# Attention on one core: the split of a tile's turned exponentials, done by one operation over both PSUM banks on ScalarE and VectorE

**Profile.** How to read it: one execution, slowest core, us unless ns; L and a number is a source line. 1 busy time by engine, 2 the same in 40 slices (tenths; PEclk the granted TensorE clock), 3 DMA queues, 4 the chain that set the end, 5 groups by cost and what they waited for, 6 DMA issues and landing times.

```text
span 738.5 us, 12159 instructions
## 1 busy us (share of the span) xinstructions
PE 705.9 (96%) x4225; PEld 647.6 (88%) x4225; DVE 460.8 (62%) x869; ACT 416.5 (56%) x804; POOL 170.1 (23%) x379
## 2 busy tenths in 40 slices
PE   5999999999899998999999999999999999899997
PEld 4899999999788897999999999999999998688885
DVE  2999988999788888553243334223233235399995
ACT  2988888889777787553233324223223233377782
POOL 6545545445644421003000000000000001112201
PEclk9999999999999999999999999999999997899999
DMA  4132120217020001451121126111112123499992
GB/s 150 33 97 71 38 87 23 87 51 229 23 87 23 22 23 50 149 171 56 32 86 44 43 86 228 58 58 58 58 58 86 55 103 132 139 299 380 350 378 77
DMA packets 43873, 78.97 MB, mean 107 GB/s; under 512 B 3993, under 2 KB 22433, under 8 KB 43808
## 3 DMA queue, kind: packets, MB, share of 16 engines
q1 hardware_dynamic: 41680, 74.26, 30.1%
q0 software_dynamic: 1280, 3.65, 1.4%
q10 hardware_dynamic: 848, 0.22, 0.1%
HBM read 63.99 MB, written 8.39 MB: 98 GB/s over the span
## 4 chain that ended last, share of the span: by engine, by line
PE 61%; DVE 1%; issue 1%; ACT 1%; DMA 1%; POOL 0%; POOLq 0%; ACTq 0%; DVEq 0%
PE psum L577 27%; PE psum L597 14%; PE psum L713 6%; PE psum L753 6%; PE psum L615 2%; PE psum L503 1%; PE psum L489 1%; PE psum L730 1%; PE psum L607 1%; DMA x_g<-y_rows,gather_row 1%; PE psum L690 1%; PE psum L519 0%; PE psum L479 0%; PE psum L480 0%; DVE w_split L1041 0%
## 5 line engine op out<-in xcount | busy, mean ns | idle before, releaser
L577 PE MATMUL psum<-xt_hi,w_split 128*128 128x384 f32 x768 | 204.8, 337 | 0.6 <-DVE tokens L1027 0.6
L577 PEld LDWEIGHTS psum<-xt_hi,w_split 128*128 128x128 f32 x768 | 139.5, 188 | 2.3 <-DVE tokens L1027 0.9
L1041 DVE TENSOR_TENSOR w_split<-weight_raw,w_split 128x1024 fp32r<-128x1024 f32 x100 | 118.8, 1220 | 23.2 <-ACT w_split L829 23.0
L577 PE MATMUL psum<-xt_lo,w_split 128*128 128x384 f32 x384 | 128.5, 335 | 0.0
L1111 DVE TENSOR_TENSOR act_raw<-silu,psum 128x384 f32<-128x384 f32 x48 | 26.6, 554 | 146.1 <-PE psum L577 146.1
L829 ACT CAST w_split<-weight_raw 128x1024 fp32r<-128x1024 f32 x100 | 102.3, 1052 | 10.9 <-DMA weight_raw<-in_moe_w_dram 9.7
L797 ACT CAST et_hi<-psum 128x384 fp32r<-128x384 f32 x192 | 88.8, 488 | 34.2 <-PE psum L489 33.5
L1008 DVE CUSTOM_DVE_ANT_0 masked<-psum,penalty 128x768 f32<-128x768 f32 x96 | 91.3, 951 | 22.5 <-issue 12.1
L1017 DVE TENSOR_TENSOR et_lo<-psum,et_hi 128x384 fp32r<-128x384 f32 x192 | 97.0, 545 | 1.1 <-ACT et_hi L797 0.9
L804 ACT ACTIVATE exps<-masked,row_bias 128x768 f32<-128x768 f32 x96 | 91.2, 950 | 9.1 <-DVE row_bias L1008 8.7
L489 PE MATMUL psum<-ident,exps 128*128 128x128 f32 x576 | 92.0, 273 | 2.7 <-ACT exps L804 1.9
(11 more groups left out here) (148 smaller groups left out, 1148.6 us busy)
## 6 DMA issues: line engine op xcount, KB each, us to landing
weight_raw<-in_moe_w_dram SPq DMA_DIRECT2D x64, 512.0 KB, 5.7
q_lh<-q_hl SPq DMA_DIRECT2D x32, 192.0 KB, 2.9
weight_raw<-in_moe_w_gate_dram SPq DMA_DIRECT2D x12, 512.0 KB, 3.5
weight_raw<-in_moe_w_val_dram SPq DMA_DIRECT2D x12, 512.0 KB, 3.6
weight_raw<-in_moe_w_out_dram SPq DMA_DIRECT2D x12, 512.0 KB, 3.7
v_raw<-in_v_dram SPq DMA_DIRECT2D x8, 384.0 KB, 4.9
y_rows<-tokens SPq DMA_DIRECT2D x12, 256.0 KB, 2.8
out_dram<-tokens SPq DMA_DIRECT2D x12, 256.0 KB, 2.9
```

What stands on the lines that cost most here:

```text
L577: m = pe.matmul(psum[:, bank, 0:HALF], wt[:, i % SLOTS, w], x[b][:, kk, cols], start=(n == 0), stop=(n == 3 * KD - 1))
L1041: dve.tensor_tensor(w_lo[:, i % SLOTS], weight_raw[:, i % STAGES], w_hi[:, i % SLOTS].bitcast(f32), ALU.subtract).then_inc(s_lo)
```

**Timings so far.**

| What | Before |
| --- | --- |
| Time, median of 3 runs | 737.85 us |
| Profiled execution, its own time | 740.31 us |
| Span of its profile | 738.5 us |
| TensorE matmul (PE) busy | 705.9 us, 96% |
| VectorE (DVE) busy | 460.8 us, 62% |
| ScalarE (ACT) busy | 416.5 us, 56% |
| Chain of waits, share of PE | 61% |
| Casts of the halves, L797 | 192 of 488 ns |
| Subtractions of the halves, L1017 | 192 of 545 ns |

**Computes.**

```python
B, H, S, D = 2, 8, 768, 64                       # q, k, v; proj is 64 x 6
q_bucket = sum(((q @ proj) > 0) * powers)        # k_bucket likewise
scores = where(q_bucket[..., :, None] == k_bucket[..., None, :], (q @ k.T) / sqrt(D), -1e9)
attn = exp(scores - max(scores))
attn = attn / (sum(attn) + 1e-9)
x = attn @ v                                     # tokens 1536 x 512
...                                              # _moe_ref, _moe2_ref
```

**Change tried.** The cast and the subtraction each take both banks in one operation. The semaphores count units where they counted halves: the cast waits for both turns, the subtraction for the whole cast, and the next unit's first turn for the whole subtraction. The turns themselves stay two, each with its own signal.

```diff
         def transpose_exps(u, half):
             if half == 0:
                 pe.wait_ge(s_exp, u + 1)
-            if u >= 1:
-                pe.wait_ge(s_et_lo, 2 * (u - 1) + half + 1)
+            if u >= 1 and half == 0:
+                pe.wait_ge(s_et_lo, u)
...
-                pe.wait_ge(s_et_lo, 2 * (g * GROUP + GROUP))
+                pe.wait_ge(s_et_lo, g * GROUP + GROUP)
...
-        def split_hi(u, half):
+        def split_hi(u):
             g, jj = divmod(u, GROUP)
-            act.wait_ge(s_et, 2 * u + half + 1)
-            if g >= 2 and half == 0:
+            act.wait_ge(s_et, 2 * u + 2)
+            if g >= 2:
                 act.wait_ge(s_pv, g - 1)
-            act.copy(et_hi[:, g % 2, half * HB:(half + 1) * HB, jj * P:(jj + 1) * P],
-                     et_ps[:, half, 0:HALF].rearrange("p (i n) -> p i n", i=HB)).then_inc(s_et_hi)
+            act.copy(et_hi[:, g % 2, :, jj * P:(jj + 1) * P].rearrange("p (b i) n -> p b i n", b=2),
+                     et_ps[:, :, 0:HALF].rearrange("p b (i n) -> p b i n", i=HB)).then_inc(s_et_hi)
...
-        def split_lo(u, half):
+        def split_lo(u):
             g, jj = divmod(u, GROUP)
-            dst = (slice(None), g % 2, slice(half * HB, (half + 1) * HB), slice(jj * P, (jj + 1) * P))
-            dve.wait_ge(s_et_hi, 2 * u + half + 1)
-            dve.tensor_tensor(et_lo[dst], et_ps[:, half, 0:HALF].rearrange("p (i n) -> p i n", i=HB),
-                              et_hi[dst].bitcast(f32), ALU.subtract).then_inc(s_et_lo)
+            dst = (slice(None), g % 2, slice(None), slice(jj * P, (jj + 1) * P))
+            dve.wait_ge(s_et_hi, u + 1)
+            dve.tensor_tensor(et_lo[dst].rearrange("p (b i) n -> p b i n", b=2),
+                              et_ps[:, :, 0:HALF].rearrange("p b (i n) -> p b i n", i=HB),
+                              et_hi[dst].bitcast(f32).rearrange("p (b i) n -> p b i n", b=2),
+                              ALU.subtract).then_inc(s_et_lo)
...
-                split_hi(u - 2, 0)
-                split_hi(u - 2, 1)
+                split_hi(u - 2)
...
-                split_lo(u - 2, 0)
-                split_lo(u - 2, 1)
+                split_lo(u - 2)
```

**Estimate beforehand.** TensorE was taken to bound attention at 2.83 us a unit; a serial loop of 3.17 us would add 0.34 x 95 = 32 us, late starts perhaps 4: 737.85 + 36 = 774 us, range 760 to 790.

**Outcome.** New time over old: 1.045, so slower.

The kernel after takes 770.83 us (median of four runs, 768.95 to 774.03) against 738.15 us before: a ratio of 1.045, 95% interval 1.0409 to 1.0492, or 33 us more. Its profiled execution took 772.01 us, with a span of 770.2 us.

The account below looks back on a forecast made before the run.

Parts of the forecast that it names:

- TensorE bounds attention: Attention stage, before the change: TensorE sets the pace at 2.83 us a unit over 95 units.
- the loop would become the bound: Attention, through the one pair of banks: turns, cast, subtraction and next turn run serially, mean 3.17 us a unit.
- the saving per operation: Casts on ScalarE, subtractions on VectorE: merging removes half an operation's fixed cost, less than 0.1 us a unit.
- The terms of the sum: One unit's loop in attention: turns 1.15 us, cast about 0.87, subtraction about 0.97, plus hand-overs, 3.22 us in all.
- the three hand-overs: Between engines in the loop: 0.04 us before the cast, about 0.07 before the subtraction, 0.12 to TensorE.
- The loop with a group between its turns: Units with one other group of transposes between TensorE's two turns, five in six: 3.22 us.
- Late starts behind other work: Casts or subtractions starting late behind other work on their engines: perhaps 4 us added in total.
- a sixth of 0.33: Units without a group of transposes between their turns, the other one in six: loop 0.33 us shorter.
- TensorE could not fill the wait: TensorE in attention: its order is fixed, so it cannot fill the wait with other work.
- later stages only shift: Stages after attention: they only shift; no further cost was given.

**Why the prediction was right, and where its sizes were off.**

The main cause of the outcome is the lost overlap in the loop through the one pair of banks. Before, the cast of the first half ran beside the turn of the second (in 95 of 96 units), its subtraction mostly beside the cast of the second (65), and the next unit's first turn had only the first half's subtraction to wait for. After, both turns, the cast, the subtraction and the next turn run strictly one after another, in about 3.14 us, where a unit took 2.83 us on average before. The number that shows it: with the half operations kept and only the waits of the change put in, the kernel took 780.21 us against 737.62 us. The wide operations themselves gave back 9.4 us of that.

- The prediction said that TensorE bounds attention with 2.83 us a unit and that the loop would become the bound with 3.17 us. The mean measured was 3.145 us, and TensorE's weight loads for the turns stood idle 45.7 us, where it had been 9.8 us.
- It said that the saving per operation would be below 0.1 us a unit, too small to matter. With both operations wide instead of halved under the same waits, 9.4 us were saved over 96 units, 0.098 us each. That was right, and the reason is in the traces: two neighbouring halves pass in 0.86 and 1.02 us, so a wide operation of 0.80 or 0.96 us takes only 0.06 us away on either engine.
- The terms of the sum: turns 1.15 us predicted and 1.17 measured; cast 0.87 and 0.80; subtraction 0.97 and 0.96; the three hand-overs 0.23 and 0.21 together. The loop with a group between its turns was to take 3.22 us and took 3.14 us. The one mis-sized term is the cast, worth 0.07 x 95 = 7 us. It was read from a pair of halves.
- Late starts behind other work were put at 4 us, with no row behind that number. The measured terms give 3.14 us less a sixth of 0.33, 3.085 us; the mean is 3.145 us, and 0.06 x 95 = 6 us remain for them. Read directly, the subtraction began on average 0.086 us after the cast's end (median 0.032) and the next turn 0.177 us after the subtraction's (median 0.147), which is 0.08 us a unit more than usual, or 8 us. Attention's split also began 1.6 us later, which the sum left out. These errors partly cancel: that 774 us lay so near 770.83 is in part luck.
- That TensorE could not fill the wait, as its program is in order, is borne out by moving work: with everything that stood between the two turns put behind both, the change took 753.61 us, 17 us less, with the same operations and waits.
- That later stages only shift held to 0.1 us (447.7 and 447.6 us from the last subtraction to the end).

The reasoning on the way was too simple in one respect, which the forecast did not need but the experiments showed. I compared a loop with a mean period and took anything below 2.83 us as free. By that rule the wide cast alone should have taken 738 to 748 us, and it took 754.97 us; the wide subtraction alone took 750.65 us. The traces show that the units of a head are unequal. This is the time from a unit's first turn to the next unit's, the median over the heads:

| Unit of the head | 1 | 2 | 3 | 4 | 5 | 6 |
| --- | --- | --- | --- | --- | --- | --- |
| before, us | 3.06 | 3.06 | 2.90 | 2.22 | 2.72 | 2.72 |
| subtraction alone wide, us | 3.09 | 3.06 | 2.84 | 2.64 | 2.93 | 2.83 |
| both wide, turns together, us | 3.08 | 3.06 | 2.85 | 2.79 | 2.93 | 2.82 |
| cast alone wide, us | 3.09 | 3.06 | 3.22 | 2.56 | 2.99 | 2.75 |
| both wide (the change), us | 3.15 | 3.15 | 3.08 | 2.97 | 3.15 | 3.15 |

A loop below the mean still lengthens the units that were shorter than itself. An estimate from the trace of before: with every unit raised to at least 2.8 us, the 95 units take 14.5 us more. The two kernels whose loop was reckoned at 2.8 us lost 13.0 us (subtraction alone) and 16.0 us (both wide, with the turns together). For the cast alone, with 2.7 us, it gives 10 of the 17.4 us; another 4.5 us are the waits of TensorE for the next head's key buckets, which grew from 7.1 to 11.6 us, behind VectorE's later work, and lengthen unit 3. Its last 3 us stay open, and no run took these parts one by one. For the change itself the mean was enough, as its loop, 3.15 us in four of the six units, is longer than even the usual longest unit of before, 3.06 us.

The Trainium skill, Perfetto Trace Analysis, section "Optimizing Scalar/DVE Operations", says that larger operations can help where the engine is saturated, and "If Scalar/Vector aren't saturated, but are causing bubbles on other engines, breaking up instructions may allow work to be completed sooner." The traces agree with the quoted sentence, read the other way round: with the operations merged both engines worked 7 to 8 us less, and the idle time of TensorE's weight loads at the turns grew by 35.9 us. Over the whole span before, VectorE was 62% and ScalarE 56% busy; within attention (22 to 291 us) it was 89% and 84%, so there they were nearer to saturated than the page's condition has it.

**What to carry to other kernels.**

Before merging two operations, look at what the first of them releases early. If they empty a buffer that exists once, write down the loop through that buffer (fill, empty, hand over, fill again) as it would run with nothing overlapped, and set it beside the busiest engine's work in each step; a few hundredths of a microsecond of fixed cost weigh little against a lost half. If the merged form is wanted all the same, keep other work out of the stretch between the fills: that alone returned half of the loss here. And don't take a loop slightly below the mean period as free, since steps are unequal and it lengthens every shorter one.

**What the runs showed of the hardware.**

The durations of neighbouring instructions mislead on what merging saves. A half cast takes 0.48 us and a whole one 0.80 us, so two halves seem to cost 0.16 us more; a half subtraction takes 0.55 us and a whole one 0.96 us, 0.14 us. But two halves issued back to back pass in 0.86 and 1.02 us, as their records overlap, and only 0.06 us are there to be saved on either engine.
